# Turning the receptances of later attention units through memory and VectorE instead of TensorE

**Trace summary.** How to read it: one execution, slowest core, us unless ns; L and a number is a source line. 1 busy time by engine, 2 the same in 40 slices (tenths; PEclk the granted TensorE clock), 3 DMA queues, 4 the chain that set the end, 5 groups by cost and what they waited for, 6 DMA issues and landing times.

```text
span 1004.1 us, 16966 instructions
## 1 busy us (share of the span) xinstructions
PE 993.9 (99%) x5568; PEld 908.0 (90%) x5568; DVE 601.0 (60%) x1181; ACT 485.5 (48%) x1188; POOL 479.0 (48%) x595
## 2 busy tenths in 40 slices
PE   8999999999999999999999999999999999999997
PEld 8888888888888888888888889999999999999997
DVE  7846655445544445445444546668666866686664
ACT  6644444334343433343434436557555755575552
POOL 6633455663665466456515704426532644262222
PEclk9999999999999999999999999999999999999999
DMA  8544334351434253232144568755755575556531
GB/s 192 121 103 111 95 84 114 80 149 63 119 92 122 70 141 107 77 108 83 59 139 149 189 225 264 253 158 160 249 158 158 161 248 159 158 163 199 158 95 51
DMA packets 164366, 140.11 MB, mean 140 GB/s; under 512 B 112433, under 2 KB 133810, under 8 KB 163762
## 3 DMA queue, kind: packets, MB, share of 16 engines
q1 hardware_dynamic: 163026, 138.77, 47.5%
q10 hardware_dynamic: 1248, 0.20, 0.1%
HBM read 105.12 MB, written 33.82 MB: 138 GB/s over the span
## 4 chain that ended last, share of the span: by engine, by line
PE 97%; DVE 1%; issue 1%; POOL 0%; DMA 0%; ACT 0%; DVEq 0%; POOLq 0%
PE ps_v L1600 15%; PE ps_g L1600 15%; PE acc L1636 15%; PE acc L1708 5%; PE acc L1706 5%; PE acc L1707 5%; PE ps_t L1556 4%; PE ps_y L1578 3%; PE ps_x L1684 2%; PE ps_x L1686 2%; PE ps_x L1685 2%; PE ps_y L1686 2%; PE ps_y L1684 2%; PE ps_y L1685 2%; PE ps_y L1574 2%; PE ps_y L1583 1%
## 5 line engine op out<-in xcount | busy, mean ns | idle before, releaser
L780 POOL TENSOR_TENSOR xh<-stage,xh 128x384 fp32r<-128x384 f32 x96 | 98.5, 1048 | 192.5 <-ACT xh L1038 191.3
L1636 PE MATMUL acc<-xh,arena 128*128 128x512 f32 x648 | 165.1, 398 | 0.0
L1600 PE MATMUL ps_v<-xh,arena 128*128 128x512 f32 x648 | 164.4, 398 | 0.0
L1600 PE MATMUL ps_g<-xh,arena 128*128 128x512 f32 x648 | 164.4, 398 | 0.0
L1600 PEld LDWEIGHTS ps_v<-xh,arena 128*128 128x128 f32 x648 | 117.8, 188 | 22.3
L1600 PEld LDWEIGHTS ps_g<-xh,arena 128*128 128x128 f32 x648 | 117.7, 188 | 22.2
L1636 PEld LDWEIGHTS acc<-xh,arena 128*128 128x128 f32 x648 | 117.7, 188 | 22.0
L932 ACT COPY dec<-ps_t 48x128 f32<-48x128 f32 x166 | 43.0, 259 | 164.4 <-PE ps_t L1551 163.3
L974 ACT CAST xh<-hid 128x512 fp32r<-128x512 f32 x72 | 44.6, 620 | 106.7 <-DVE hid L1285 106.7
L1707 PE MATMUL acc<-arena,xh 128*128 128x384 f32 x276 | 92.2, 334 | 0.0
L1708 PE MATMUL acc<-arena,xh 128*128 128x384 f32 x276 | 92.2, 334 | 0.0
(11 more groups left out here) (257 smaller groups left out, 2371.7 us busy)
## 6 DMA issues: line engine op xcount, KB each, us to landing
arena<-w_parts SPq DMA_DIRECT2D x160, 384.0 KB, 3.5
w_parts<-xh SPq DMA_DIRECT2D x24, 512.0 KB, 2.9
raw<-in_r SPq DMA_DIRECT2D x24, 192.0 KB, 3.7
raw<-in_v SPq DMA_DIRECT2D x24, 192.0 KB, 3.9
y<-y_stage SPq DMA_DIRECT2D x6, 768.0 KB, 4.1
dec<-y SPq DMA_DIRECT2D x4, 1152.0 KB, 7.3
w_down<-xh SPq DMA_DIRECT2D x12, 384.0 KB, 2.6
arena<-w_down SPq DMA_DIRECT2D x4, 1152.0 KB, 6.3
```

Source lines behind the costliest of these rows:

```text
L780: pool.tensor_tensor(h_part(p, u, 1), sig[:, u, :], h_part(p, u, 0).bitcast(f32), ALU.subtract).then_inc(hlo2_done, 1)
L1600: last = pe.matmul(out_ap, lhs, rhs, start=(done == 0), stop=(done == total - 1))
L1636: last = pe.matmul(acc[m][:, 0:tokens(n)], x, z, start=(f == 0 and e == 0), stop=(f == NF - 1 and e == 2), skip_group_check=True)
```

**Starting point.**

- time, median of 3: 1004.84 us (1004.36 to 1005.73)
- the profiled execution: 1005.67 us, its span 1004.1 us
- TensorE matmul / weight load busy: 993.9 us (99%) / 908.0 us (90%)
- VectorE / ScalarE / GpSimd busy: 601.0 us (60%) / 485.5 us (48%) / 479.0 us (48%)
- granted TensorE clock, mean: 0.998
- chain that ended last: PE 97%, DVE 1%, issue 1%
- 200 to 300 us: TensorE / VectorE / ScalarE / GpSimd: 100.00 / 48.71 / 38.82 / 56.98 us

**Reference program.**

```python
for t in range(S):                       # B, H, S, D = 4, 8, 768, 48
    kt, vt, rt = (k[:, :, t], v[:, :, t], r[:, :, t])
    cur = einsum('bhd,bhe->bhde', u * kt, vt)
    y[:, :, t] = einsum('bhd,bhde->bhe', rt, state + cur)
    state = w * state + einsum('bhd,bhe->bhde', kt, vt)
x = y as (3072, 384)
xn = x / sqrt(mean(x * x) + 1e-6) * rms_g
h = (silu(xn @ w_gate) * (xn @ w_val)) @ w_out           # 384 -> 1536 -> 384
out = (sigmoid(h @ w_gate2) * (h @ w_val2)) @ w_out2     # 384 -> 1536 -> 384
```

**Modification.** From chunk 8 on (unit 32) TensorE transposes only the keys. The scaled receptances of a chunk are stored to memory and loaded in two halves (two units each) into `r_blocks` with their 32x32 blocks in transposed places; VectorE's transpose of every block then gives `rT`. VectorE turns a half in the position four after the start of the unit two ahead of it. The scores of such a unit wait for its half. ScalarE no longer copies the receptances out of PSUM for these units. GpSimd scales the next chunk before it finishes the bonus of this one. Units 20 to 31 are placed from position 1 on instead of 2. The tile `junk` is gone; its writes go to the bonus tile of the same chunk.

```diff
+FIRST_SENT = 8
+        r_rows = nc.dram_tensor("r_rows", (2, 2, P, 2 * P), f32, kind="Internal").ap()
-        junk = sb("junk", [P, DM + 1], mybir.dt.bfloat16)
+        r_blocks = sb("r_blocks", [P, 2 * P])
...
-                begins[2 + n * 28 // (last - first) if j == 0 else 3 * NF * j - 4 + n * 32 // (last - first)] = a
+                begins[1 + n * 29 // (last - first) if j == 0 else 3 * NF * j - 4 + n * 32 // (last - first)] = a
...
+        def half_of(a):
+            return a // 2 - 2 * FIRST_SENT
+
+        def half_turned_at(at):
+            if begins.get(at) == PAIRS * FIRST_SENT:
+                return 0
+            a = begins.get(at - 4)
+            if a is None or a % 2 or a < PAIRS * FIRST_SENT or a + 2 >= UNITS:
+                return None
+            return half_of(a + 2)
...
+            def send_receptances(c):                                     # SyncE
+                sp.wait_ge(r_scaled, c - FIRST_SENT + 1)
+                if c >= FIRST_SENT + 2:
+                    sp.wait_ge(halves_turned, 2 * (c - FIRST_SENT - 1))
+                sp.dma_start(r_rows[c % 2].rearrange("s p n -> p s n"),
+                             r_dec[:, c % 2, :, :].rearrange("p (s h) d -> p s (h d)", s=2)).then_inc(r_sent, 16)
+
+            def load_half(c, half):
+                n = 2 * (c - FIRST_SENT) + half
+                sp.wait_ge(r_sent, 16 * (c - FIRST_SENT + 1))
+                if n:
+                    sp.wait_ge(halves_turned, n)
+                for b in range(4):
+                    src = r_rows[c % 2, half].rearrange("(q t) (a b i) -> b t a q i", q=4, a=2, b=4)[b]
+                    sp.dma_start(r_blocks[32 * b:32 * (b + 1), :].rearrange("t (a q i) -> t a q i", a=2, q=4),
+                                 src).then_inc(r_blocks_in, 16)
...
+            send_receptances(8)
+            load_half(8, 0)
             send_rows(7)
             load_blocks(7)
+            load_half(8, 1)
...
+                if c + 1 < NC:
+                    send_receptances(c + 1)
+                    load_half(c + 1, 0)
                 store_part(i)
                 if c * P == FIRST[j + 1]:
                     store_y1(j - 1)
+                if c + 1 < NC:
+                    load_half(c + 1, 1)
                 send_rows(c)
                 load_blocks(c)
                 store_part(i + 1)
...
-                finish_bonus(c)                                          # GpSimd
                 if c < NC - 1:
                     scale(c + 1)
+                finish_bonus(c)
                 part_lo(i)
...
-                    act.copy(kT[rows, a % RING, e, :], src[rows, 0:P])   # ScalarE
-                act.copy(rT[0:HW, a % RING, :], src[0:HW, P:2 * P]).then_inc(turned_read, 1)
+                    last = act.copy(kT[rows, a % RING, e, :], src[rows, 0:P])
+                    if a >= PAIRS * FIRST_SENT and e:
+                        last.then_inc(turned_read, 1)
+                if a < PAIRS * FIRST_SENT:
+                    act.copy(rT[0:HW, a % RING, :], src[0:HW, P:2 * P]).then_inc(turned_read, 1)
...
+            def turn_half(n):                                            # VectorE
+                dve.wait_ge(r_blocks_in, 64 * (n + 1))
+                a = PAIRS * FIRST_SENT + 2 * n
+                dve.wait_ge(unit_done, a - 1)
+                for e in range(2):
+                    last = dve.transpose(rT[:, (a + e) % RING, :], r_blocks[:, e * P:(e + 1) * P])
+                last.then_inc(halves_turned, 1)
...
                 if ended_before(at, 1) is not None and at > 1:           # VectorE, in a position
                     normalise(ended_before(at, 1))
+                if half_turned_at(at) is not None:
+                    turn_half(half_turned_at(at))
                 if blocks_turned_at(at) is not None:
                     turn_blocks(blocks_turned_at(at))
...
-                pe.transpose(unit_bank(a)[0:HW, 0:P], both(k_dec, c % 2, pair), ident)
-                pe.transpose(unit_bank(a)[0:HW, P:2 * P], both(r_dec, c % 2, pair), ident).then_inc(turned, 1)
+                last = pe.transpose(unit_bank(a)[0:HW, 0:P], both(k_dec, c % 2, pair), ident)
+                if a < PAIRS * FIRST_SENT:
+                    last = pe.transpose(unit_bank(a)[0:HW, P:2 * P], both(r_dec, c % 2, pair), ident)
+                last.then_inc(turned, 1)
 
             def scores(a):
                 pe.wait_ge(turned_read, a + 1)
+                if a >= PAIRS * FIRST_SENT:
+                    pe.wait_ge(halves_turned, half_of(a) + 1)
```

More of the change, by code:

```diff
@@ L241, in fused_attention_ffn @@
         y_blocks_in = sem("y_blocks_in")
+        r_scaled = sem("r_scaled")
+        r_sent = sem("r_sent")
+        r_blocks_in = sem("r_blocks_in")
+        halves_turned = sem("halves_turned")
         stored = [sem(f"stored{c}") for c in range(CB2)]
@@ L355, in weights_loaded, with unused @@
             return weights_in[m % RING], 48 * (m // RING + 1)
+        def unused(c):
+            return bonus[:, c % 2, :].bitcast(mybir.dt.bfloat16)[:, 0:DM + 1]
         def heads(ap):
@@ L659, in scale @@
                     pool.wait_ge(unit_done, PAIRS * (c - 1))
-                if c >= CHUNKS_AHEAD:
+                if c >= FIRST_SENT:
+                    if c >= FIRST_SENT + 2:
+                        pool.wait_ge(r_sent, 16 * (c - FIRST_SENT - 1))
+                    pool.tensor_tensor(r_dec[:, c % 2, :, 0:D], heads(rr), heads(r_fac[:, :]), ALU.mult).then_inc(r_scaled, 1)
+                elif c >= CHUNKS_AHEAD:
                     pool.tensor_tensor(r_dec[:, c % 2, :, 0:D], heads(rr), heads(r_fac[:, :]), ALU.mult)
@@ L942, in mean_square @@
                 act.wait_ge(y_done, c + 1)
-                act.activation(junk[:, :], y_eps[:, :], ACT.Square, scale=DM ** -0.5,
+                act.activation(unused(c), y_eps[:, :], ACT.Square, scale=DM ** -0.5,
                                accum_out=stat[:, 0:1]).then_inc(square_done, 1)
@@ L1061, in _ @@
             act.wait_ge(pads_done, 8)
-            act.activation(junk[:, 0:1], stat[:, 4:5], ACT.Sigmoid)
+            act.activation(unused(0)[:, 0:1], stat[:, 4:5], ACT.Sigmoid)
             act.wait_ge(fac_turned, 1)
@@ L1169, in _ @@
                     act.wait_ge(g_chunk_in, 16 * i + 16)
-                    act.activation(junk[:, 0:DM], y[:, :], ACT.Square, scale=DM ** -0.5,
+                    act.activation(unused(0)[:, 0:DM], y[:, :], ACT.Square, scale=DM ** -0.5,
                                    accum_out=stat[:, 0:1]).then_inc(g_square, 1)
```

**Outcome.** New time over old: 1.0159, so slower.

The kernel after takes 1020.51 us (median of 4 executions, 1019.68 to 1022.65) against 1004.69 us before (1004.36 to 1005.73). The ratio is 1.0159, 95% interval 1.0144 to 1.0175: slower by about 16 us. The profiled execution took 1019.8 us, its span is 1017.9 us (1004.1 before).

What follows compares the result with a forecast made beforehand. Beside the blocks TensorE never idles, so its stream was taken to set the time. 1004.8 - 7 (transposes) + 17 (late scores) + 1 (first halves) = 1015.8 us, taken as 1013, range 1004 to 1019; slower given 0.75.

Steps and rivals of the forecast that it cites:

- The saving: TensorE, 64 units from chunk 8 on: one receptance transpose fewer each, holding the stream 0.11 us, so 7 us gained.
- The holes behind the head sums: TensorE's scores wait for second halves VectorE turns after head sums awaiting GpSimd's bonus product: 12 x 1.4 = 17 us lost.
- One correction: ScalarE's cast ahead of GpSimd's chain comes about 0.3 us sooner without the copy, cutting the scores' delay from 1.7 to 1.4 us.
- The way to the other side: GpSimd's reordered work makes bonus products early enough, waits vanish and only the 7 us count: 998 us; faster given 0.17.
- Nothing given back in the next chunk: GpSimd was idle before its chain, so a microsecond lost in one chunk is not regained in the next.
- The first halves: VectorE turns them behind the state update and bonus addition and they just make it; 1 us allowed for all.
- The claim that the transfers should fit: The new receptance transfers have about four positions, some 11 us, each and should fit.
- The placing of units 20 to 31: The position by which these units move was claimed to be worth next to nothing.
- The step from the sum: The sum of 1015.8 us was lowered to 1013 us because the one chunk shown is among the later ones.

**Why the prediction was wrong in size and right in sign.**

The kernel was forecast at 1013 us, between 1004 and 1019, and took 1020.51 us. The main cause is shown: VectorE turned the second half of each chunk's receptances (two of its four units) behind head sums that wait for GpSimd's bonus product, in twelve chunks the scores that need the half came 1.3 to 1.7 us late, and TensorE, which sets the time, stood still for 18.7 us. With these turns alone moved ahead of the head sums the kernel fell from 1.0159 to 1.0010 of the time of the kernel before. This loss was foreseen. What took the kernel beyond the forecast was a second, smaller one that was put at nothing: the new places of units 20 to 31, 3.2 us.

- **The saving, forecast at 7 us.** Right in the trace, high in the time. From the starts of neighbouring weight loads a receptance transpose was put at 0.11 us. With every hole ahead of scores removed (the second halves turned ahead of the head sums, the placing undone, the chunk loads issued behind the receptances) the first layer's stage was 6.4 us shorter, 0.10 us each, and TensorE ended 6.5 us sooner; but the kernel took 1000.35 us against 1005.44, 5.1 us less, since the span ended 7.9 us after TensorE's last matmul and not 5.6, for a reason that is not shown. With the transposes put back the time rose by 4.6 us. The shown duration of 0.27 us would have given 17 us: neighbouring starts are the better measure. The Trainium skill, in Perfetto Trace Analysis, Tensor Engine Instruction, says why: the profiler estimates the end of a matmul and does not observe it. The same skill, in TensorE: Matmul & The Clock Gate, Back-to-back issue gap, has about 81 ns per pair of load and matmul with 128 columns, without naming a data type, from which an estimate is 5.2 us for 64; the measured 4.6 to 6.4 us agree with it.
- **The holes behind the head sums, forecast as 12 times 1.4, 17 us.** Right in place, cause and number: there were twelve holes, 18.7 us, of which 1.4 us (12 x 0.12) came back in the scores themselves. One correction in it was wrong. ScalarE's cast, behind which GpSimd's chain begins, was to come 0.3 us sooner for want of a copy, and so shorten each hole. It did come sooner: in chunk 15 it starts 1.40 us after the start of a transpose before (294.12 to 295.52) and 1.15 us after it now (300.55 to 301.70). But TensorE, with a transpose less in each turn, reaches the scores sooner too: they were due 7.69 us after that transpose before (301.81) and 7.48 us after it now (308.03). So the head sums started 0.65 us after the scores' load was due before (302.46) and 0.60 us after it now (308.63). A chain and its deadline had both been shortened, and only one was counted.
- **The way to the other side, 998 us.** It needed GpSimd's bonus products early enough once its work was reordered. They were not: the twelve head sums waited 28.4 us for them before and 26.3 us after.
- **Nothing given back in the next chunk.** Right. GpSimd was idle before that chain, and each of the twelve chunks paid again. That the other four chunks open a block and have no such wait was also right.
- **The first halves, allowed 1 us.** In the kernel after they had no hole at all. The claim that the transfers should fit held there, but with no room to spare: with the second halves on time, some first halves landed late and cost holes of 2.6 us (units 20 to 31 in their old places) and 3.4 us (in the new ones), until SyncE issued the chunk loads behind them. That the late second halves had given the transfers their time is the likely reading.
- **The placing of units 20 to 31, forecast at next to nothing.** This is the step that failed. It cost one hole of 3.2 us; with the placing alone undone the hole was gone and the kernel took 1017.81 us and not 1020.51, which lies within the forecast 1004 to 1019. The forecast weighed the position by TensorE's work, which it does not change, and did not look at the order that it makes on VectorE: a normalisation that waits for GpSimd (6.29 us here) moved ahead of a mask that TensorE waits for.
- **The step from the sum, 1015.8 us, down to 1013 us.** It went the wrong way. It had one chunk's number, 1.4 us, and the thought that others would be milder. Eight of twelve holes were 1.7 us and four 1.3 us, so the mean was 1.6 us.

The list in us: the kernel before 1004.7, less 5 for the transposes (by the times), plus 17.3 for the holes at scores (18.7 less the 1.4 that came back), nothing for first halves, plus 3.2 for the hole at the mask: 1020.2, measured 1020.5. The forecast sum of 1015.8 lacked the 3.2, its saving was 2 too large, and its 1 for the first halves did not come. That its 17 for the holes came so close is in part luck: 0.3 was taken off each hole for a gain that did not come, and against that stand four shorter holes and the 1.4 that came back, neither of them counted.

That VectorE, ScalarE and GpSimd work strictly in order is also what the Trainium skill states in Perfetto Trace Analysis, Tensor Engine Instruction. The trace agrees for VectorE: in chunk 15 the half was turned as soon as the head sums were over, without a wait for its transfer, after VectorE had been idle for 1.77 us.

**What to carry to other kernels.**

When work moves off the engine that sets the time onto one with half its time free, don't ask whether it has room, but behind which wait it will stand in that engine's program, and when its result is due. An engine's waits that cost nothing before become costly as soon as something that the critical engine needs is placed behind them; list them in the trace of before and place the new work ahead of them. Put short, urgent transfers ahead of long ones that have time, and price a change of order on every engine, not only on the one whose work it seems to move.

**What was not expected of the hardware.**

In the profiled execution of the kernel with only the second halves turned sooner, the clock fell at the end of the hole of 3.2 us near 100 us. Length of the stretch, busy us of TensorE's matmuls and weight loads, VectorE, ScalarE and GpSimd, then the granted clock (a share of 2.4 GHz), DMA share and GB/s:

```profile
90.00:95.00 5.00, 5.00 (x28) 4.19 (x27) 2.76 (x5) 2.41 (x8) 0.00 (x0) 1.00 0.39 116
95.00:100.00 5.00, 3.30 (x17) 2.47 (x15) 0.52 (x1) 0.91 (x1) 3.45 (x4) 1.00 0.03 9
100.00:105.00 5.00, 3.92 (x15) 3.53 (x16) 2.25 (x6) 2.08 (x7) 2.01 (x2) 0.56 0.26 64
105.00:110.00 5.00, 5.00 (x22) 4.12 (x20) 1.71 (x3) 1.75 (x3) 0.00 (x0) 0.76 0.88 206
110.00:115.00 5.00, 5.00 (x29) 4.19 (x27) 3.79 (x7) 1.83 (x7) 0.00 (x0) 1.00 0.24 45
```

Finer stretches place the fall and the rise:

```profile
100.00:100.50 0.50, 0.00 (x0) 0.00 (x0) 0.50 (x2) 0.00 (x0) 0.00 (x0) 1.00 0.00 0
100.50:101.00 0.50, 0.00 (x0) 0.00 (x0) 0.50 (x2) 0.27 (x1) 0.00 (x0) 0.55 0.05 22
101.00:102.00 1.00, 0.92 (x5) 0.92 (x5) 0.65 (x2) 0.35 (x1) 0.00 (x0) 0.50 0.50 186
106.50:107.00 0.50, 0.50 (x2) 0.40 (x2) 0.00 (x0) 0.00 (x0) 0.00 (x0) 0.50 1.07 308
107.00:108.00 1.00, 1.00 (x7) 0.86 (x7) 0.11 (x1) 0.00 (x0) 0.00 (x0) 0.81 1.03 297
```

And the loads of a product right behind the hole, from its timeline:

```profile
101.08 0.50 PEld L1646 LDWEIGHTS ps_y<-state,rT 128*128 128x128 f32 x2 [3.20 <-DVE scoreT L1274]
103.06 3.54 PEld L1672 LDWEIGHTS ps_v<-xh,arena 128*128 128x128 f32 x9
107.58 1.92 PEld L1708 LDWEIGHTS acc<-xh,arena 128*128 128x128 f32 x9
```

TensorE's last load had ended at 97.88 and its last matmul at 98.30, and from about 100.5 us the granted clock was at its lower level, 1.2 GHz, for some 7 us: nine loads took 3.54 us where they take 1.92 us at 2.4 GHz. From the first load behind the hole to the down product's loads it took 6.50 us (101.08 to 107.58); in the kernel after, with the same hole and the clock at 1.00 throughout, the same work took 3.57 us (100.56 to 104.13). So the clock cost 2.9 us more, and the hole about twice what it shows. This execution took 1009.54 us, the median of that kernel was 1006.51 us.

The same hole thus brought the clock down in one profiled execution and not in another. The mean granted clock of every execution fits that: of the kernel after the two that took 1019.7 and 1019.8 us had 1.000, and those of 1021.2 and 1022.7 us had 0.998 and 0.995; with the second halves turned sooner the three shortest (1004.5 to 1005.2 us) had 0.999 and the two longest (1009.5 and 1011.0 us) 0.995. With the second halves turned sooner and units 20 to 31 in their old places, so without that hole, the executions still spread over 3.2 us at 0.998 to 1.000, so the clock is not the only thing that spreads them.

A short hole costs slightly less than it shows: behind a hole of 1.7 us the scores' loads took 0.52 us and not 0.64 us.
